# Small attention products of a fused kernel moved from 128 array rows to 64, spread over four quarters of the array

**Trace summary.** One profiled execution on the slowest core, in us unless ns is written; L12 is line 12 of the kernel. 1 busy time (PEld: TensorE's weight loads), 2 busy tenths in 40 slices (PEclk: granted clock), 3 DMA queues, 4 the chain that ended last, 5 costly groups with the idle time before them and its releaser, 6 DMA issues.

```text
span 944.1 us, 20905 instructions
## 1 busy us (share of the span) xinstructions
PE 868.9 (92%) x9148; PEld 743.6 (79%) x9148; DVE 428.9 (45%) x641; ACT 265.8 (28%) x464; POOL 285.4 (30%) x392
## 2 busy tenths in 40 slices
PE   2326699999999999999999999999999999999998
PEld 2326588878888888888888888887898989898988
DVE  6936365574566456645544444434323232323231
ACT  2211343233223322332233233633222222122221
POOL 4147898813941394139400000721000000000000
PEclk8658899999999999999999999999999999999999
DMA  7976764165424532353223134012020202010000
GB/s 185 220 142 148 160 148 102 52 138 132 106 60 97 131 105 60 93 129 80 64 63 91 36 95 123 9 51 67 1 67 1 67 1 67 0 67 1 34 1 34
DMA packets 123435, 76.27 MB, mean 81 GB/s; under 512 B 94320, under 2 KB 107120, under 8 KB 123344
## 3 DMA queue, kind: packets, MB, share of 16 engines
q1 hardware_dynamic: 121088, 73.89, 31.7%
q10 hardware_dynamic: 2256, 1.05, 0.4%
HBM read 53.18 MB, written 20.45 MB: 78 GB/s over the span
## 4 chain that ended last, share of the span: by engine, by line
PE 89%; DMA 3%; DVE 3%; SPq 3%; issue 1%; ACT 0%; ACTq 0%; DVEq 0%
PE psum L71 25%; PE psum L73 24%; PE psum L72 24%; PE psum L667 3%; PE psum L605 2%; PE psum L591 2%; PE psum L616 2%; PE psum L655 2%; PE psum L674 2%; PE psum L631 1%; PE psum L642 1%; DMA dram_f<-sol_f 1%; SPq L372 1%; DMA kz_first<-in_kT 1%; SPq L326 1%
## 5 line engine op out<-in xcount | busy, mean ns | idle before, releaser
L967 DVE TENSOR_TENSOR sq<-relu 128x512 f32<-128x512 f32 x96 | 76.2, 793 | 151.2 <-ACT relu L1103 151.1
L73 PE MATMUL psum<-x_lo,wb 128*128 128x512 f32 x324 | 126.3, 390 | 0.0
L72 PE MATMUL psum<-x_hi,wb 128*128 128x512 f32 x324 | 126.3, 390 | 0.0
L71 PE MATMUL psum<-x_hi,wb 128*128 128x512 f32 x324 | 126.2, 389 | 0.0
L71 PE MATMUL psum<-x_hi,win 128*128 128x512 f32 x288 | 116.3, 404 | 9.0 <-DVE x_lo L956 7.9
L1103 ACT ACTIVATE relu<-psum 128x512 f32<-128x512 f32 x96 | 57.3, 597 | 228.6 <-PE psum L73 228.6
L104 POOL TENSOR_TENSOR sol_tmp<-sol_b,sol_f 128x31 f32<-128x31 f32 (+15 forms) x155 | 90.1, 581 | 84.6 <-DMA sol_b<-dram_b 72.7
L71 PE MATMUL psum<-sq_hi,wout 128*128 128x512 f32 x288 | 114.2, 396 | 1.0 <-DVE sq_lo L972 1.0
L72 PE MATMUL psum<-x_hi,win 128*128 128x512 f32 x288 | 113.2, 393 | 0.0
L73 PE MATMUL psum<-x_lo,win 128*128 128x512 f32 x288 | 113.1, 393 | 0.0
L73 PE MATMUL psum<-sq_lo,wout 128*128 128x512 f32 x288 | 112.4, 390 | 0.0
(11 more groups left out here) (99 smaller groups left out, 1280.0 us busy)
## 6 DMA issues: line engine op xcount, KB each, us to landing
kz<-in_kT SPq DMA_DIRECT2D x40, 192.0 KB, 3.5
v_t<-in_vn SPq DMA_DIRECT2D x12, 384.0 KB, 3.5
qa<-in_qT SPq DMA_DIRECT2D x24, 192.0 KB, 3.8
nz<-in_kn SPq DMA_DIRECT2D x24, 192.0 KB, 4.3
x2T<-x SPq DMA_DIRECT2D x6, 768.0 KB, 4.1
x_raw<-x2T SPq DMA_DIRECT2D x6, 768.0 KB, 4.6
out_dram<-o_t SPq DMA_DIRECT2D x24, 192.0 KB, 1.9
raw_wb<-in_w SPq DMA_DIRECT2D x18, 192.0 KB, 4.4
```

Of the source, the lines that this page charges most:

```text
L71: nc.tensor.matmul(out, lhs_hi, rhs_hi, start=first, stop=False)
L72: nc.tensor.matmul(out, lhs_lo, rhs_hi, start=False, stop=False)
L73: return nc.tensor.matmul(out, lhs_hi, rhs_lo, start=False, stop=last)
L967: nc.vector.tensor_tensor(d.sq[:], d.relu[:], d.relu[:], ALU.mult).then_inc(s.sq_ready, 1)
```

**Old kernel.**

| | before |
|---|---|
| time, median of 3 runs (us) | 948.68 (947.76 to 949.23) |
| span of the profiled execution (us) | 944.1 |
| TensorE matmuls busy | 868.9 us (92%), 9148 records |
| VectorE / ScalarE / GpSimd busy | 45% / 28% / 30% |
| chain that ended last: TensorE's share | 89% |
| DMA | 123,435 packets, 76.27 MB |

**Reference program.**

```python
# q, k, v: (4, 8, 768, 48); beta: (4, 8, 768); float32
k_n = k / (norm(k, axis=-1) + 1e-6)
state = zeros((4, 8, 48, 48))
for t in range(768):
    y[:, :, t] = q[:, :, t] @ state
    v_old = state^T k_n[:, :, t]
    state = state + beta[:, :, t] * outer(k_n[:, :, t], v[:, :, t] - v_old)
x = y.transpose(0, 2, 1, 3).reshape(3072, 384)
h = maximum(x @ w_in, 0)                 # w_in 384 x 2048
x = h * h @ w_out                        # w_out 2048 x 384
h = max(x @ w1, x @ w2, x @ w3)          # each 384 x 768
out = h @ w_out2                         # 768 x 384
```

**Patch.** The 64-row halves of the `kz` tile now hold the k^T of batches 0 and 1 (row half 0) and of batches 2 and 3 (row half 1), without the zero rows of the other half, so the tile has half its size. `kk`, `k_s`, `qk` and `f_d` take operands of 64 partitions. In `kk`, `k_s` and `f_d` successive products go through the quarters (row half, column half) = (0,0), (1,1), (0,1), (1,0), and the products of one row half write one PSUM bank; `qk` uses two of the quarters. `y`, `su` and the blocks of F keep 128 rows. The loads of k, q and kn keep their number, with two runs of 8 units in place of one of 16; the swap of the coefficients takes four DMAs in place of two, and VectorE waits for four. The diff, cut to its core:

```diff
+ROWS = BATCH * BP // 2
+TILES = ((0, 0), (1, 1), (0, 1), (1, 0))
...
-        "kz": ([P, 2, PAIRS, CH], F32, 1), "qa": ([P, 2, PAIRS, CH], F32, 1), "nz": ([P, 2, PAIRS, HD], F32, 1),
+        "kz": ([P, PAIRS, CH], F32, 1), "qa": ([P, 2, PAIRS, CH], F32, 1), "nz": ([P, 2, PAIRS, HD], F32, 1),
...
+        def slot(h, j):
+            return h * ROWS + j
...
             def load_k(c, scanned):
-                for h in range(2):
-                    sp.dma_start(d.kz[half(h, HD), h], kT[c // 2, h, :, units(c), :]).then_inc(s.kz_in, 16)
+                for r in range(2):
+                    sp.dma_start(by_head(d.kz[half(r, HD)]), features(kT, c, r)).then_inc(s.kz_in, 16)
...
             def load_swapped(i):
...
-                for h in range(2):
-                    sp.dma_start(d.c_swap[half(1 - h), cols], d.c_all[half(h), cols]).then_inc(s.cs_in, 16)
+                to_heads = d.c_swap[:, cols].rearrange("p (c h j) -> p c h j", c=STEPS, h=2)
+                by_batch = d.c_all[:, cols].rearrange("p (c r j) -> p c r j", c=STEPS, r=2)
+                for r, h in TILES:
+                    sp.dma_start(to_heads[half(1 - r), :, h], by_batch[half(h), :, r]).then_inc(s.cs_in, 16)
...
-                for p in range(PAIRS):
-                    for h in range(2):
-                        last = nc.tensor.matmul(square_out(b0, p, h), kz[:, h, p, :], kz[:, h, p, :], start=True, stop=True)
+                for j in range(ROWS):
+                    for r, h in TILES:
+                        k = kz[half(r), slot(h, j), :]
+                        last = nc.tensor.matmul(square_out(b0, r * ROWS + j, h), k, k, start=True, stop=True)
                 last.then_inc(s.kk_done, 1)
...
                 for p in range(PAIRS):
-                    for h in range(2):
-                        last = nc.tensor.matmul(square_out(b0, p, 1 - h), d.kz[:, h, p, :], d.qa[:, h, p, :], start=True, stop=True)
+                    for r in range(2):
+                        at = (p + ROWS * r) % PAIRS
+                        last = nc.tensor.matmul(square_out(b0, at, 1 - r), d.kz[half(r), at, :], d.qa[half(r), r, at, :], start=True, stop=True)
                 last.then_inc(s.qk_done, 1)
...
-                for p in range(PAIRS):
-                    for h in range(2):
-                        last = nc.tensor.matmul(thin_out(6, p, h), d.kz[:, h, p, :], sw_of(h, p), start=True, stop=True)
+                for j in range(ROWS):
+                    for r, h in TILES:
+                        at = slot(h, j)
+                        last = nc.tensor.matmul(thin_out(6, r * ROWS + j, h), d.kz[half(r), at, :], sw_of(r, at)[half(r)], start=True, stop=True)
                 last.then_inc(s.ks_done, 1)
...
-                for p in range(PAIRS):
-                    for h in range(2):
-                        last = nc.tensor.matmul(thin_out(4, p, 1 - h), d.fz[:, h, p, :], d.d_t[:, p * HD:(p + 1) * HD], start=True, stop=True)
+                for j in range(ROWS):
+                    for r, h in TILES:
+                        u = r * ROWS + j
+                        last = nc.tensor.matmul(thin_out(4, slot(h, j), 1 - r), d.fz[half(h), h, u, :], d.d_t[half(h), u * HD:(u + 1) * HD],
+                                                start=True, stop=True)
                 last.then_inc(s.fd_done, 1)
```

More of the change, by code:

```diff
@@ L144, in build @@
     half_win = {n: win_t[n] for n in ("win0", "win1")}
-    first = allocate(nc, renamed("fp", shared) | renamed("fp", half_win) | {"kz_first": ([P, 2, PAIRS, CH], F32, 3)}
+    first = allocate(nc, renamed("fp", shared) | renamed("fp", half_win) | {"kz_first": ([P, PAIRS, CH], F32, 3), "room_in_win": ([P, 3 * PAIRS * CH], F32, 1)}
                      | renamed("fp", {"wout0": wout_t["wout0"]}) | {"cg_first": ([P, PAIRS, CH], F32, 3),
@@ L287, in build, with batch_units, by_head, features @@
         block = ctx.enter_context(nc.Block())
+        def batch_units(c, r):
+            at = c % 2 * PAIRS + r * ROWS
+            return slice(at, at + ROWS)
+        def by_head(t):
+            return t.rearrange("p (h j) n -> p h j n", h=2)
+        def features(a, c, r):
+            return a[c // 2, :, :, batch_units(c, r), :].rearrange("h e u t -> e h u t")
         @block.sync
@@ L291, in load_k @@
             def load_k(c, scanned):
-                for h in range(2):
-                    sp.dma_start(d.kz[half(h, HD), h], kT[c // 2, h, :, units(c), :]).then_inc(s.kz_in, 16)
+                for r in range(2):
+                    sp.dma_start(by_head(d.kz[half(r, HD)]), features(kT, c, r)).then_inc(s.kz_in, 16)
             def load_k_first(c):
                 sp.wait_ge(s.kt_zero, c)
-                for h in range(2):
-                    sp.dma_start(kz_of[c][half(h, HD), h], kT[c // 2, h, :, units(c), :]).then_inc(kt_in[c], 16)
+                for r in range(2):
+                    sp.dma_start(by_head(kz_of[c][half(r, HD)]), features(kT, c, r)).then_inc(kt_in[c], 16)
             def load_q(c):
@@ L302, in load_q @@
                     sp.wait_ge(s.y_done, c)
-                for h in range(2):
-                    sp.dma_start(d.qa[half(h, HD), h], qT[c // 2, h, :, units(c), :]).then_inc(s.q_in, 16)
+                for r in range(2):
+                    sp.dma_start(by_head(d.qa[half(r, HD), r]), features(qT, c, r)).then_inc(s.q_in, 16)
             def load_kn(c):
@@ L308, in load_kn @@
                     sp.wait_ge(s.su_done, c)
-                for h in range(2):
-                    sp.dma_start(d.nz[half(1 - h), h], kn[c // 2, half(h), units(c), :]).then_inc(s.kn_in, 16)
+                for r in range(2):
+                    sp.dma_start(by_head(d.nz[half(1 - r), r]), kn[c // 2, :, batch_units(c, r), :].rearrange("(h t) u e -> t h u e", h=2)).then_inc(s.kn_in, 16)
             def load_v(c):
@@ L664, in y @@
                     pe.wait_ge(s.d_ready, 2)
-                for p in range(PAIRS):
+                for u in range(PAIRS):
                     for h in range(2):
-                        last = nc.tensor.matmul(y_out(h, p), sw_of(h, p, CH), d.qa[:, h, p, :], start=True, stop=True)
+                        r, at = u // ROWS, slot(h, u % ROWS)
+                        last = nc.tensor.matmul(y_out(h, u), sw_of(r, at, CH), d.qa[:, r, at, :], start=True, stop=True)
                 last.then_inc(s.y_done, 1)
@@ L672, in su @@
                 for p in range(PAIRS):
-                    for h in range(2):
-                        last = nc.tensor.matmul(thin_out(4, p, h, HD), d.nz[:, h, p, :], sw_of(h, p), start=True, stop=True)
+                    for r in range(2):
+                        last = nc.tensor.matmul(thin_out(4, p, r, HD), d.nz[:, r, p, :], sw_of(r, p), start=True, stop=True)
                 last.then_inc(s.su_done, 1)
@@ L878, in take_fd @@
                 if c % 2 == 0:
-                    dve.wait_ge(s.cs_in, 32 * (c // 2 + 1))
+                    dve.wait_ge(s.cs_in, 64 * (c // 2 + 1))
                 dve.wait_ge(s.fd_done, c + 1)
```

**Outcome.** Change in run time: -1.2%.

The changed kernel takes 938.81 us (935.13 to 939.97) against 948.95 us in the same comparison; the ratio is 0.988, 95% interval 0.9857 to 0.9902. That is faster by 10.1 us by the medians (11.4 by the ratio), where 26 were forecast.

A forecast was written before the change was run, and what follows sets the result against it. TensorE was taken as the bottleneck from 200 us to the end of attention. Savings of 24 us (28 batches), 3 us (q k) and the opening's, less swap issues and possible waits, summed to about -26 us: 923 us, range 910 to 946.

The forecast's parts named there:

- the rule by which the batches become faster: TensorE's attention batches: weight loads into different row halves run side by side, a record falling from 31 ns towards 16 to 18.
- the batch's time: k k^T, k S and F d behind 100 us: about 1.15 us a batch, 0.85 less; 28 batches save 24 us.
- q k: Its 10 batches alternate row halves only on two quarters: 0.3 us saved each, 3 us.
- every microsecond that an attention batch gives up there is taken off the end: From 200 us to the end of attention: TensorE is the bottleneck, 99.9 of 100 us busy, so batch savings shorten the kernel.
- a few microseconds: Part of the gain that may come back as waits on VectorE or on loads.
- The way to the other side: Loads into different row halves stay serial, batches keep 2.0 us, drains grow, opening pays swaps: 952 us; slower had chance 0.15.
- the swap's two added transfers: In the opening, two more issues of the coefficient swap cost 2 x 0.6 us on the sync queue's chain.
- the opening: At low clock, k k^T batches save 1 to 2 us, half of k's zero fill about 0.9; swap issues cost 2 x 0.6.
- products in different column halves do not overlap: TensorE's batches: loads of such products stay serial, time following weight columns loaded, about 30 ns a record for 64.

**Why the prediction was wrong.**

The forecast was right in the direction and in how much faster the batches become. It was wrong in how much of that reaches the end of the kernel, and half wrong in the rule by which the batches become faster.

**Main cause.** The change makes TensorE's small batches faster by 26 us, and 10 us of that reach the time. Most of the rest is lost because in three of the five cycles that overlap attention with the MLP the sync queue's chain of DMA issues and landings was already about as long as TensorE's work beside it. With fast batches TensorE arrives first and waits: 9.5 us of waits for the blocks and for k, against 2.0 before. Two runs that only change the order of issues show it. With the transfers that swap the halves of the coefficients issued later, so that the queue no longer waits for the norms before it stores the solved blocks, the changed kernel took 929.26 us in place of 938.81. The same move in the kernel before gave 948.52 us in place of 949.65. So the queue's order is worth 9.5 us with batches of 1.1 us and 1.1 us with batches of 2.0 us (8.6 and 2.5 by the ratios).

**Right: the batch's time, by a rule that is half right.** The prediction took a batch of 32 products from 2.0 to 1.15 us, 28 batches, 24 us. Measured are 1.08 us, and 28 x 0.92 = 25.8 us. TensorE's busy time fell by 27 us. The prediction had the halving come from loads that overlap in different row halves only. What counts is how many places of the array take turns, and that went from two to four; both rules give a halving for these three batches, so that the number came out was in part luck. The batch of q k tells them apart (below).

**Wrong, and the step that cost the forecast: "every microsecond that an attention batch gives up there is taken off the end."** Of 26 us some 10 were. This rested on TensorE being 99.9 of 100 us busy before. That share says that hardly anything else was longer; it does not say by how much the others were shorter. The sign was in the trace of before: TensorE stood 0.72 us before one blocks batch and 1.28 before another, each time behind loads that the sync queue had just issued. Take the stretch from the start of the even chunk's k k^T to the start of that batch:

- kernel before: k k^T at 204.0, blocks batch at 225.8, 21.8 us with 0.7 of waiting, so 21.1 of work
- changed kernel: 206.9 to 228.3, 21.4 us with 3.1 of waiting, so 18.3 of work

Three batches fell from 2.00 to 1.08 us in this stretch, and the stretch is 0.4 us shorter. The forecast did name "a few microseconds" that may come back as waits. Its terms come to 27.7 to 28.7 us and its sum to 26, so 2 to 3 us stood in the sum for them. The waits alone grew by 7.5 us. The way to the other side that the prediction named, loads in different row halves that stay serial and batches that keep their 2.0 us, did not come about.

**Wrong in size: the swap's two added transfers.** The prediction gave them 1.2 us, once, in the opening. With the two transfers of before put back the changed kernel took 933.96 us, 5 us less; with four transfers the kernel before took 951.69 us against 950.26 with two. They stand on the same queue's chain in three cycles too, at 0.6 us an issue. That they cost more once TensorE is fast fits these two numbers (5 us against 1.4), whose intervals overlap.

**Wrong: q k.** Its 10 batches were given 0.3 us each, 3 us, because their products now alternate between row halves. They took 1.87 us against 1.88. The step that failed here is that products in different column halves do not overlap. With other orders of the products in the changed kernel one quarter of the array alone took 55 ns a record, two quarters 28 to 30 whichever they were, two in the same rows included, and four 17. In the kernel before all four kinds alternated between two places, the column halves, each over 128 rows, at 29 to 31 ns. That such products, of 128 rows, overlapped all along is likely by this and was not tested by itself. q k alternates between two quarters now, so it stands still; the other three went from two places to four. The Trainium skill, "TensorEngine Tiling (Array Packing)", section "Key Properties", says that different tiles can load weights and multiply in parallel; this case agrees, with 55, 28 and 17 ns for one, two and four quarters. Sixty-four rows with two places in turn gave little by themselves: k S, with two quarters that share the rows, took 1.81 us against 2.00, and the whole kernel, with k k^T, k S and F d in such orders, 947.78 us against 949.65.

**The rest of the sum**, from the profiled pair. From the ReLU of the MLP's first unit to that of its last the changed kernel gained 12.2 us (4.45 us behind at the start, 7.75 ahead at the end) of 25.8. Of the 13.6 missing, 7.5 are the waits above. The end of the first cycle lost 2.5: VectorE was held by GpSimd just there (below). At 228 us the wait also cost clock: the granted clock fell from full speed, 2.4 GHz, to 1.2 GHz behind the 3.06 us of idle time, and the unit around that wait grew by 1.5 us more than the wait explains. With the swap issued later TensorE stood 1.11 us at this place, and the clock stayed at full speed. 2.1 us are spread thinly, among them 0.8 at another blocks batch. Windows of the changed kernel, start:end, length, TensorE's busy time, then the granted clock (1.00 is full speed), DMA's busy share and GB/s:

```profile
222.00:226.00 4.00, 3.23 (x133) 1.00 0.68 111
226.00:228.00 2.00, 0.00 (x0) 1.00 0.82 237
228.00:230.00 2.00, 1.70 (x65) 0.82 0.71 239
230.00:232.00 2.00, 2.00 (x6) 0.50 0.01 3
232.00:234.00 2.00, 2.00 (x8) 0.83 0.00 0
```

**Open: the opening.** The profiled execution starts its first unit 4.45 us later than that of before. But the execution of before that the trace shows is a short one. The changed kernel's profiled execution took 1.9 us more than its span (938.16 for 936.3); by that, an estimate, the one of before with its 944.1 took 946 us, below all of the 19 times of that kernel in the largest comparison (946.47 to 952.66). And the kernel before with four swaps, 5.4 us later at the same place, was only 1.4 us slower in the medians. So the opening's share is probably smaller: the median difference of 10.1 less the 12.2 of the cycles leaves a loss of about 2 us, an estimate that mixes medians with one pair of executions. It was not isolated; the forecast had the opening as a gain of about 1 us.

**What to carry to other kernels.**

A busy share near 100% says which engine is longest, not by how much: before a shorter stage is counted, follow the next longest chain through the same stretch (here a DMA queue's issues and landings, one behind another) and take its slack as the ceiling of the gain. When small products are packed, count the distinct quarters of the array that successive products use, not whether rows or columns differ. After an engine gets faster, look first at what the issuing queue waits for early and could do later: here the small transfers of four swaps, issued behind later loads, gave as much again as the whole change.

**What the runs showed of the hardware.**

A VectorE instruction with two inputs in SBUF did not run beside a long GpSimd operation. The timelines (start, duration, what) of VectorE in the kernel before, of VectorE in the changed kernel, and of GpSimd in the changed kernel:

```profile
190.74 1.75 DVE L828 TENSOR_TENSOR rows<-rows 128x1536 f32<-128x1536 f32 x1
```

```profile
190.22 3.54 DVE L851 TENSOR_TENSOR rows<-rows 128x1536 f32<-128x1536 f32 x1
```

```profile
189.75 2.53 POOL L115 TENSOR_TENSOR sol_b<-sol_f,units_t 128x1024 f32<-128x1024 f32 x1
```

In the kernel before the instruction took 1.75 us: GpSimd's operation had started 1.5 us earlier, at 188.28, and was over. With the swap put back to two transfers it was the next one that was held (the square of 128x512 took 1.73 us and not 0.68), and with the late swap a subtraction of 128x512 (2.50 in place of 0.69). With the late swap one more subtraction of 128x512 was held, at 201.00 (2.38 us), beside GpSimd's operation of 200.78 to 202.83; TensorE's wait for it came to 4.68 us. So a shift of a microsecond between the two engines decided whether 1 to 2 us of VectorE's time were lost. The Trainium skill, "SBUF — State Buffer", section "SBUF: two separate sides", says that VectorE with two SBUF inputs and GpSimd share one port pair as an exclusive lock; these rows agree: each held instruction ended only behind GpSimd's.
